# Attention: value products of both heads in two column halves, kept transposed and scaled there

### What is the reference?

```python
def _attn_ref(q, k, v, proj):                  # 2 batches, 8 heads, 768 rows, 64 columns
    mask = q_bucket[:, :, :, None] == k_bucket[:, :, None, :]
    scores = scale * np.matmul(q, k.transpose(0, 1, 3, 2))
    scores = np.where(mask, scores, -1000000000.0)
    scores = scores - np.max(scores, axis=-1, keepdims=True)
    attn = np.exp(scores)
    attn = attn / (np.sum(attn, axis=-1, keepdims=True) + 1e-09)
    return np.matmul(attn, v).astype(np.float32)

x = attn_out.transpose(0, 2, 1, 3).reshape(B * S, H * D)      # 1536 tokens x 512
x = (s * np.maximum(x @ w_in, 0) ** 2 + b) @ w_out            # d_ff 2048
return _moe2_ref(x, ...)                                      # 8 experts, one expert for each token
```

### Which lines change?

The pair's tiles go by chunks of six: three tiles of head 0 and the same three rows' tiles of head 1. The turned probabilities are kept once, unrounded, by ScalarE, and v is loaded and used as it is. The value products take plain float32: for each of the six key tiles one product with 64 columns of weights for head 0 into partitions 0 to 63 of the bank, one for head 1 into partitions 64 to 127. They are issued in two bursts of six for each chunk, at four of the 12 tiles. The result stays transposed: VectorE copies the inverse row sums 64 times wide for each head, TensorE transposes that (six transposes a pair), and VectorE multiplies oT by it into x_cols, from which ScalarE and VectorE take the two parts of the first layer's operand. GpSimd no longer splits v, and the operands of the scores are held twice, for the pair in use and the next.

```diff
-CHUNKS_PER_PAIR = TILES_PER_PAIR // CHUNK_TILES
+CHUNKS_PER_PAIR = QT // CHUNK_TILES
+TILES_PER_CHUNK = 2 * CHUNK_TILES
...
-BACK_TILES = (10, 1, 4, 7)
+BACK_TILES = (1, 4, 7, 10)
+PV_STEPS = {7: (0, 0, 3), 10: (0, 3, 6), 1: (1, 0, 3), 4: (1, 3, 6)}
+BACK_PARTS = ((0, 2), (2, 3))
+OT_TILES = {11: 0, 5: 1}
...
+def head_tile(tt):
+
+    c, r = divmod(tt, TILES_PER_CHUNK)
+    z, j = divmod(r, CHUNK_TILES)
+    return c, z, CHUNK_TILES * c + j
...
-        pt_hi = [sb(f"pt_hi{c}", [P, QT, CHUNK], F32R) for c in range(2)]
-        pt_lo = [sb(f"pt_lo{c}", [P, QT, CHUNK], F32R) for c in range(2)]
-        vs = [sb(f"vs{z}", [P, QT, 2 * HD], F32R) for z in range(2)]
+        pt = [[sb(f"pt{c}{z}", [P, QT, CHUNK], F32) for z in range(2)] for c in range(CHUNKS_PER_PAIR)]
+        v_sb = [sb(f"v_sb{b}", [P, 2, QT, HD], F32) for b in range(2)]
...
-            def load_v(i, z, first):
-                if not first:
-
-                    sp.wait_ge(v_split, i * 4 + (2 * z - 2))
-                sp.dma_start(raw_v[z][:, :, :], v[ds(i * 2 + z, 1), :, :, :].rearrange(
-                    "a p t d -> (a p) t d")).then_inc(v_in[z], 16)
+            def load_v(i):
+
+                if i >= 2:
+                    sp.wait_ge(pv_done, (i - 1) * CHUNKS_PER_PAIR)
+                for z in range(2):
+                    sp.dma_start(v_sb[i % 2][:, z, :, :], v[i * 2 + z, :, :, :]).then_inc(v_in[i % 2], 16)
...
-            def split_v(i, z, first):
-                pool.wait_ge(v_in[z], i * 16 + 16)
-                if not first:
-
-                    pool.wait_ge(pv_done, i * CHUNKS_PER_PAIR + (2 * z - 2))
-                head = raw_v[z][:, :, :]
-                copied(vs[z][:, :, 0:HD], head, 1.0, v_split, i * 4 + (2 * z + 1))
-                hold()
-                G.tensor_tensor(vs[z][:, :, HD:2 * HD], head, vs[z][:, :, 0:HD].bitcast(F32),
-                                ALU.subtract).then_inc(v_split, 1)
-                pool.wait_ge(v_split, i * 4 + (2 * z + 2))
...
-            def round_units(i, tt, first):
-
-                c, j = divmod(tt, CHUNK_TILES)
-                if j == 0 and not (first and c < 2):
+                                     accum_out=row_sum[:, c, r, 0:1]).then_inc(exp_done, 1)
+
+            def keep_units(i, tt, first):
+
+                c, z, j = head_tile(tt)
+                if tt % TILES_PER_CHUNK == 0 and not first:
 
                     act.wait_ge(pv_done, i * CHUNKS_PER_PAIR + (c - 1))
+                q = P * (j % CHUNK_TILES)
                 for h in range(2):
                     act.wait_ge(units_done, tile_unit(i, tt, h) + 1)
-                    nc.scalar.activation(pt_hi[c % 2][:, 3 * h:3 * h + 3, P * j:P * j + P],
+                    nc.scalar.activation(pt[c][z][:, 3 * h:3 * h + 3, q:q + P],
                                          unit(tt, h).rearrange("p (k q) -> p k q", k=3),
-                                         ACT.Copy).then_inc(hi_done, 1)
+                                         ACT.Copy).then_inc(units_kept, 1)
 
             def keep_oT(i, c, first):
                 act.wait_ge(pv_done, i * CHUNKS_PER_PAIR + (c + 1))
-                if not (first and c < 2):
-
-                    act.wait_ge(x_done, i * CHUNKS_PER_PAIR + (c - 1))
-                nc.scalar.activation(oT[c % 2][:, :], ps[:, PV, 0:CHUNK], ACT.Copy).then_inc(oT_done, 1)
+                if not first:
+
+                    act.wait_ge(x_done, i * len(BACK_TILES) + (2 * c - 2))
+                nc.scalar.activation(oT[c][:, :], ps[:, PV, 0:CHUNK], ACT.Copy).then_inc(oT_done, 1)
+
+            def round_x_cols(c, k):
+
+                nc.scalar.activation(xt_hi[c][:, k, :], x_cols[:, k, 512 * c:512 * c + 512],
...
-                if tt in BACK_TILES:
-                    c = BACK_TILES.index(tt)
-                    if c == 0:
-                        keep_x(i, c, z)
-                    elif not first:
-                        keep_x(i - 1, c, z)
+                if tt in BACK_TILES and not first:
+                    c, part = divmod(BACK_TILES.index(tt), 2)
+                    lo, hi = BACK_PARTS[part]
+                    v_.wait_ge(oT_done, (i - 1) * CHUNKS_PER_PAIR + (c + 1))
+                    keep_x(i - 1, c, lo, hi, beside(z, P * (hi - lo)))
...
-            def rest_units(i, tt):
-
-                c, j = divmod(tt, CHUNK_TILES)
-                for h in range(2):
-                    v_.wait_ge(hi_done, i * (2 * TILES_PER_PAIR) + (2 * tt + h + 1))
-                    sl = (slice(None), slice(3 * h, 3 * h + 3), slice(P * j, P * j + P))
-                    nc.vector.tensor_tensor(pt_lo[c % 2][sl], unit(tt, h).rearrange(
-                        "p (k q) -> p k q", k=3), pt_hi[c % 2][sl].bitcast(F32), ALU.subtract).then_inc(units_free, 1)
...
-            def keep_x(i, c, side):
+            def widen_inv(i, c):
 
                 v_.wait_ge(inv_done, i * CHUNKS_PER_PAIR + (c + 1))
-                z, hc = divmod(c, 2)
-                dst = x_rows[:, ds(i, 1), CHUNK_TILES * hc:CHUNK_TILES * (hc + 1), HD * z:HD * z + HD]
-                nc.vector.tensor_tensor(dst.rearrange("p a t d -> p (a t) d"),
-                                        beside(side, CHUNK_TILES * HD).rearrange("p (t d) -> p t d", t=CHUNK_TILES),
-                                        row_inv[:, c, :].unsqueeze(2).to_broadcast([P, CHUNK_TILES, HD]),
-                                        ALU.mult).then_inc(x_done, 1)
+                nc.vector.tensor_copy(inv_wide[c][:, :, :, :], row_inv[:, c, :].rearrange(
+                    "p (z j) -> p j z", z=2).unsqueeze(3).to_broadcast([P, CHUNK_TILES, 2, HD])).then_inc(inv_widened, 1)
+
+            def keep_x(i, c, lo, hi, inv):
+
+                b, k = divmod(i, BATCH_PAIRS)
+                first_tok = SEQ * b + CHUNK * c
+                nc.vector.tensor_tensor(x_cols[:, k, first_tok + P * lo:first_tok + P * hi], inv,
+                                        oT[c][:, P * lo:P * hi], ALU.mult).then_inc(x_done, 1)
+
+            def rest_x_cols(c, k):
+
+                v_.wait_ge(xt_hi_done, KT * c + k + 1)
+                nc.vector.tensor_tensor(xt_lo[c][:, k, :], x_cols[:, k, 512 * c:512 * c + 512],
+                                        xt_hi[c][:, k, :].bitcast(F32), ALU.subtract).then_inc(xt_lo_done, 1)
...
-            def rest_xt(t):
-
-                v_.wait_ge(xt_hi_done, t + 1)
-                nc.vector.tensor_tensor(xt_lo[:, :, P * t:P * t + P], ps[:, xt_bank(t), :].rearrange(
-                    "p (k q) -> p k q", k=KT), xt_hi[:, :, P * t:P * t + P].bitcast(F32),
-                    ALU.subtract).then_inc(xt_lo_done, 1)
-
-            def last_rows(c):
-                v_.wait_ge(back_done, c)
-                keep_x(PAIRS - 1, c, 1)
-
-            rest_xt(0)
-            rest_units(PAIRS - 1, TILES_PER_PAIR - 1)
-            add_eps(PAIRS - 1, 3)
-            last_rows(1)
-            invert(PAIRS - 1, 3)
-            for t in range(1, 4):
-                rest_xt(t)
-            last_rows(2)
-            last_rows(3)
+            add_eps(PAIRS - 1, 1)
+            invert(PAIRS - 1, 1)
+            widen_inv(PAIRS - 1, 1)
+            for c in range(CHUNKS_PER_PAIR):
+                v_.wait_ge(last_back, c + 1)
+                v_.wait_ge(oT_done, (PAIRS - 1) * CHUNKS_PER_PAIR + (c + 1))
+                keep_x(PAIRS - 1, c, 0, CHUNK_TILES, ps[:, 4 + c, 0:CHUNK])
...
-            def turn_back(i, c, z):
-
-                pe.wait_ge(oT_done, i * CHUNKS_PER_PAIR + (c + 1))
-                for j in range(CHUNK_TILES):
-                    last_mm = mm(beside(z, CHUNK_TILES * HD)[:, HD * j:HD * j + HD], oT[c % 2][:, P * j:P * j + P],
-                                 fold, start=True, stop=True)
+            def turn_inv(i, c, lo, hi, dst):
+
+                pe.wait_ge(inv_widened, i * CHUNKS_PER_PAIR + (c + 1))
+                for j in range(lo, hi):
+                    last_mm = nc.tensor.transpose(dst[:, P * (j - lo):P * (j - lo) + P],
+                                                  inv_wide[c][:, j, :, :].rearrange("p z d -> p (z d)"), ident)
                 return last_mm
...
-                if tt in BACK_TILES:
-                    c = BACK_TILES.index(tt)
-                    if c == 0:
-                        last_mm = turn_back(i, c, tt % 2)
-                    elif not first:
-                        last_mm = turn_back(i - 1, c, tt % 2)
+                if tt in BACK_TILES and not first:
+                    c, part = divmod(BACK_TILES.index(tt), 2)
+                    lo, hi = BACK_PARTS[part]
+                    last_mm = turn_inv(i - 1, c, lo, hi, beside(tt % 2, P * (hi - lo)))
                 last_mm.then_inc(scores_done, 1)
...
-            def times_v(i, c, part, first):
-
-                z = c // 2
-                if part == 0:
-
-                    pe.wait_ge(units_free, tile_unit(i, CHUNK_TILES * c + 2, 1) + 1)
-                    pe.wait_ge(v_split, i * 4 + (2 * z + 2))
```

(118 more changed lines are left out.)

210 lines of the change are left out of this document (94 added, 116 removed).

### What did one profiled run look like?

The page is one execution under the profiler, slowest core; times in us unless marked ns, Lnnn a source line. Parts: engine busy times, 40 slices in busy tenths (PEclk is TensorE's granted clock), DMA queues, the critical chain, the costliest instruction groups (busy, mean ns, idle before and its releaser), DMA issues.

```text
span 710.9 us, 11848 instructions
## 1 busy us (share of the span) xinstructions
PE 695.2 (98%) x3838; PEld 579.8 (82%) x3838; DVE 431.8 (61%) x823; ACT 326.3 (46%) x642; POOL 265.0 (37%) x270
## 2 busy tenths in 40 slices
PE   7999999999999999999999999999999999999995
PEld 3788889889999988888888888888885788888884
DVE  6989989999998854558446545544395611233110
ACT  4767878778788742223212222122244222443221
POOL 4686677666776830045006301700000222121121
PEclk9999999999999999999999999999998999999998
DMA  8923221232150110003001100010144551101011
GB/s 280 264 57 101 67 57 56 56 101 67 56 174 2 60 60 1 1 0 119 0 1 59 59 0 0 1 60 0 60 171 141 182 189 47 44 32 44 30 61 48
DMA packets 22224, 49.95 MB, mean 70 GB/s; under 512 B 3288, under 2 KB 5720, under 8 KB 22168
## 3 DMA queue, kind: packets, MB, share of 16 engines
q1 hardware_dynamic: 19184, 41.07, 18.6%
q0 software_dynamic: 2480, 7.87, 3.4%
q10 hardware_dynamic: 504, 0.29, 0.1%
HBM read 42.92 MB, written 6.55 MB: 70 GB/s over the span
## 4 chain that ended last, share of the span: by engine, by line
PE 92%; SPq 3%; DMA 2%; POOL 1%; ACT 1%; issue 1%; POOLq 0%; ACTq 0%
PE ps L1519 8%; PE ps L1544 8%; PE ps L1693 6%; PE ps L1695 6%; PE ps L1694 6%; PE ps L1734 6%; PE ps L1735 6%; PE ps L1736 6%; PE ps L1558 4%; PE ps L1559 4%; PE ps L1794 3%; PE ps L1796 3%; PE ps L1795 3%; PE ps L1829 3%; PE ps L1827 3%; PE ps L1828 3%
## 5 line engine op out<-in xcount | busy, mean ns | idle before, releaser
L766 ACT ACTIVATE pt_hi<-ps 128x384 fp32r<-128x384 f32 x192 | 87.8, 498 | 48.5 <-PE ps L1544 29.9
L1056 DVE TENSOR_TENSOR pt_lo<-ps,pt_hi 128x384 fp32r<-128x384 f32 x192 | 100.3, 551 | 14.1 <-ACT pt_hi L766 11.4
L819 ACT ACTIVATE relu<-ps 128x512 f32<-128x512 f32 x48 | 28.7, 598 | 173.6 <-PE ps L1695 173.6
L1047 DVE TENSOR_REDUCE neg_max<-ps 128x1 f32<-128x768 f32 x96 | 90.9, 947 | 0.3 <-PE ps L1519 0.3
L1544 PE MATMUL ps<-cst,probs 128*128 128x128 f32 x576 | 90.2, 275 | 0.1
L755 ACT ACTIVATE probs<-ps,neg_max 128x768 f32<-128x768 f32 x96 | 87.0, 906 | 3.5 <-DVE neg_max L1047 3.1
L1241 DVE TENSOR_TENSOR sq<-relu 128x512 f32<-128x512 f32 x48 | 36.4, 759 | 70.9 <-ACT relu L819 70.6
L1544 PEld LDWEIGHTS ps<-cst,probs 128*128 128x128 f32 x576 | 69.5, 144 | 8.7 <-issue 4.5
L1693 PE MATMUL ps<-xt_hi,wi_hi 128*128 128x512 f32 x192 | 75.8, 395 | 0.0
L1695 PE MATMUL ps<-xt_hi,wi_lo 128*128 128x512 f32 x192 | 74.9, 390 | 0.0
L1734 PE MATMUL ps<-wo_hi,g_hi 128*128 128x512 f32 x192 | 74.9, 390 | 0.0
(11 more groups left out here) (207 smaller groups left out, 1469.7 us busy)
## 6 DMA issues: line engine op xcount, KB each, us to landing
w_raw<-w SPq DMA_DIRECT2D x16, 512.0 KB, 6.5
raw_q<-qT SPq DMA_DIRECT2D x30, 192.0 KB, 3.6
raw_k<-kT SPq DMA_DIRECT2D x29, 192.0 KB, 3.2
wi_raw<-w_in SPq DMA_DIRECT2D x4, 1024.0 KB, 5.0
wo_raw<-w_out SPq DMA_DIRECT2D x4, 1024.0 KB, 5.4
pair_raw<-kT SPq DMA_DIRECT2D x8, 384.0 KB, 11.3
pair_raw<-qT SPq DMA_DIRECT2D x8, 384.0 KB, 9.8
raw_v<-v SPq DMA_DIRECT2D x16, 192.0 KB, 2.9
```

The source lines that it names most:

```text
L1047: nc.vector.tensor_reduce(neg_max[:, z:z + 1], score_bank(z), AX, ALU.max, negate=True).then_inc(max_done, 1)
L1056: nc.vector.tensor_tensor(pt_lo[c % 2][sl], unit(tt, h).rearrange("p (k q) -> p k q", k=3), pt_hi[c % 2][sl].bitcast(F32), ALU.subtract).t ...
```

### How long did it take before?

| what | value |
|---|---|
| device time, median of 3 (lowest to highest) | 710.16 us (708.83 to 712.76) |
| span of the profiled execution (its own time) | 710.9 us |
| PE busy (matmuls) | 695.2 us, 98% |
| DVE / ACT / POOL busy | 431.8 / 326.3 / 265.0 us |
| 120 to 150 us (middle of the attention), of 30 us: PE / DVE / ACT / POOL busy | 30.00 / 27.55 / 23.45 / 20.70 us |
| PE granted clock from 0 to 400 us, share of full speed | 1.00 |
| chain that ended last, share of PE | 92% |
| PE L1544, transposes of the probabilities, x576 | 90.2 us, mean 275 ns |
| PE L1558 and L1559, value products, x192 each | 72.7 and 64.7 us, mean 379 and 337 ns |
| PE L1488, turning back, x192 | 24.9 us, mean 266 ns |
| PE L1568, transposes of x_rows, x48 | 5.9 us, mean 272 ns |
| DVE L1056, pt_lo, x192 | 100.3 us, mean 551 ns |
| ACT L766, pt_hi, x192 | 87.8 us, mean 498 ns |
| ACT L755, exponential, x96 | 87.0 us, mean 906 ns |

### What was predicted before the run?

TensorE was taken to bound the attention. Eight pairs saving 22 to 28 us plus 5.3 for x_rows' transposes made 27 to 33 us, less 3 for waits and the end: 682 us, range 671 to 698.

### Did it help?

The edit cost 1.4% of the run time.

| | before | changed |
|---|---|---|
| device time, median (lowest to highest) | 709.5 us (708.57 to 712.76), 4 runs | 719.57 us (718.79 to 721.18), 4 runs |
| ratio, 95% interval | | 1.0139 [1.0112, 1.0167] |
| span of the profiled execution | 710.9 us | 719.3 us |
| PE / DVE / ACT / POOL busy | 695.2 / 431.8 / 326.3 / 265.0 us | 690.8 / 345.8 / 321.0 / 238.9 us |

The change makes the kernel 1.4% slower. The forecast was 682 us, 671 to 698. Every engine is less busy than before, and the span is 8.4 us longer.

The account below looks back on a forecast made before the run.

Parts of the forecast that it names:

- TensorE bounds the attention, so only its own stream counts.: Middle of the attention: PE busy all of 30 us, DVE 27.55; only what leaves PE's stream counts.
- Both halves run at the same time, 0.71 us for 384 columns.: Value products: column strips run together, as in the bucket products, 768 columns in 1.42 us, so 0.71 for 384.
- 1.0 to 1.8 us saved a pair on the products.: Value products of a pair: twelve groups, 9.5 us, become twelve steps of 8.5, perhaps 7.7 us.
- 1.7 us saved on turning back.: Turning back, per pair: four times 0.61 us, 2.4 us, goes; six transposes at 0.11 us, 0.7, come in.
- 3 us off for waits and the end.: Attention: 3 us taken off the saving for PE waiting on ScalarE after bursts and for the attention's end.
- 5.3 us for the transposes of x_rows.: Transposes of x_rows: all 48 go; eight take 0.88 us, 48 take 5.3 us.
- The strongest way to the other side is halves that do not overlap, 750 us.: Value products: without overlap 17 us a pair, 7.5 more, kernel near 750 us; chance of slower 0.07.

Follow-up runs that it names:

- the best version: Against the kernel with both first-pair repairs, six bursts and rest of k on VectorE: last two pairs' hash q and k loaded later; 700.37 us, 0.9863 of the kernel before.

### Why was the prediction wrong?

The main cause of the slower time is pair 0 of the attention, the first pair of heads, 40.00 us instead of 30.21. TensorE waits there 9.0 us instead of 2.6, because the change also reordered the tiles and GpSimd's work: the second head is needed at the fourth tile instead of the seventh, and the masks of the next pair's first head were placed only after both heads had been split. Behind each wait TensorE runs for a while at its lower clock. With the masks placed right after the first head's split and nothing else changed, the kernel takes 712.55 instead of 719.57 us, 7.0 of the 10.1 us by which the medians differ; pair 0 falls by 6.2 us, and the rest is within what executions differ by behind the attention. With the second head's data loaded earlier as well, pair 0 takes 30.57 us. The prediction read the middle of the attention and never asked what the new order does to the first pair.

The steady part, where the forecast put most of its gain (2.8 to 3.5 us in each of eight pairs), gave nothing: pairs 1 to 6 take 0.2 to 0.4 us more than before. Of the 37.6 us between the forecast of 682 us and the measured 719.6, an estimate from the figures below puts 14 on TensorE's own work in the pairs, 9 on waits in pairs 1 to 7 beyond the 3 us allowed, 10 on pair 0 and 2.5 on the time behind the last exponential.

- **"TensorE bounds the attention, so only its own stream counts."** True of the kernel before, where the chain of waits in the middle names TensorE alone. It stopped being true with the change: behind most bursts the chain runs through the scores (0.90 us), maximum (0.96) and exponential (about 1.0) before TensorE may form the scores of the next tile but one.
- **"Both halves run at the same time, 0.71 us for 384 columns."** Right. A burst, the six products issued in one piece for three key tiles, takes 2.09 us, 0.70 for each; with both heads in the same half it takes 4.01 us, and the kernel 778.5 us.
- **"1.0 to 1.8 us saved a pair on the products."** Too much. The bursts themselves take 8.35 us a pair, but each holds up the transposes before it by a further 0.17 us (six transposes take 0.57 us to the next start, 0.75 before a burst). So they cost 9.0 us against 9.4 before: 0.4 saved.
- **The neighbours of the products, which the sum left out.** In the kernel before, eight of a pair's 12 tiles had their transposes three and three on either side of the products, at 0.50 us a tile, and four had six in a row at about 0.6; now all are six in a row. Without the hold-up by bursts that is 6.8 us against 6.4, and the 12 tiles' scores take 9.7 us against 9.3: 0.8 us a pair given back.
- **"1.7 us saved on turning back."** Right, 2.4 us before against 0.65.
- **The sum of TensorE's own work.** Put together from such distances for pair 6, which has no bucket products, a pair is 28.3 us before (scores 9.3, transposes 6.4, products 9.4, turning back 2.45, masks 0.7), all of its period of 28.31. After, it is 26.9 (9.7, 6.8, 9.0, 0.65 and 0.7): 1.4 us saved, not 2.8 to 3.5. This is the step that failed in the sum: the products were priced too low and the transposes and scores beside them put at nothing.
- **"3 us off for waits and the end."** This is the other step that failed. Against 26.9 us of own work the plain pairs take 28.7 to 28.8: 1.8 to 1.9 us of waits, and 1.5 in a pair with bucket products. The kernel before had none. The prediction named the right place, behind the bursts, but its price was too low and its reason did not bear out. It blamed ScalarE's load; with half of ScalarE's copies given to VectorE the kernel stayed at 717.9 us and the plain pair grew by 0.3 us. What helps is a shorter burst: with six bursts of two key tiles own work grows to 27.5 us, the waits fall to 0.1 (27.6 us measured), and the kernel takes 711.0 us although pair 0 still takes 39.9.
- **"5.3 us for the transposes of x_rows."** They are gone, but the time behind the last exponential fell by 2.8 us only, from 466.3 to 463.5. Eight of the 48 had stood just ahead of the last exponential, so some 4.4 us was to be had behind it. Where the rest went was not tried; one part that the trace shows is a wait of 0.63 us for ScalarE's copy ahead of the last chunk's products.
- **"The strongest way to the other side is halves that do not overlap, 750 us."** The wrong rival. The other side was reached by waits.

What stays open: why four bursts leave almost 2 us of waits. Their length bears on it: with two bursts of six key tiles, and nothing else changed, the waits of a plain pair rise from 1.8 or 1.9 to 2.5 us. With six bursts of two they all but vanish, though that variant also moved the scaling, the copies of oT and some bucket products. The order around the burst bears on it too (moving the burst ahead of its tile's transposes, with no work added, made pairs 0.25 to 0.5 us longer). The scaling standing before the maximum is worth only about 0.3 us. Sharing ScalarE's copies did not help, but it loaded VectorE, so their part is not isolated. That two score banks allow too little work ahead of a 2.09 us burst is what the chain suggests; a third bank was not tried, as the kernel uses all eight banks of PSUM.

With six bursts, GpSimd's order mended, the second head's data loaded earlier, one subtraction moved to VectorE and late hash data loaded later, the kernel takes 700.4 us, 0.9863 [0.9803, 0.9923] of the kernel before. So the form of the products is worth having; its placement lost it.

### What carries over to other kernels?

A block of work that is cheaper in one piece still blocks an in-order engine for its whole length: compare its length with what the other engines have in flight (here two score tiles) before counting the saving, and split it until the chain of waits names the bounding engine alone, as six bursts did here (711.0 against 719.6 us). When tiles are reordered, read the first round of the pipeline by itself, with each operand's arrival against its new first use; the steady part does not show it. Count transitions as terms of their own: the distance between starts of neighbouring groups changed by 0.03 to 0.17 us a piece when the neighbours changed. Over a pair that came to some 1.6 us (an estimate: 8 x 0.07 for the transposes, 12 x 0.03 for the scores, 4 x 0.17 ahead of the bursts), about half of the forecast saving.

### What did the runs show of the hardware?

Plain float32 products of 128x384 into two 64-column halves cost 0.64 us for each two products side by side, plus 0.16 us once for each burst (1.44, 2.09 and 4.02 us for two, three and six such steps). The order counts: with six products, alternating halves took 2.09 us, three in one half and then three in the other 2.78, all in one half 4.01.

The granted clock dropped for a part of 10 us around 530 to 550 us in some profiled executions (0.72 in the kernel before, 0.66 in the changed one) and not in others (1.00 throughout that stretch with GpSimd's order mended and in the best version). In the changed kernel's execution it was at the lower level (1.2 GHz) from 542 to 548 us:

```profile
538.00:540.00 2.00, 2.00 (x21) 1.95 (x19) 2.00 (x2) 1.34 (x4) 0.00 (x0) 1.00 0.96 308
542.00:544.00 2.00, 2.00 (x6) 0.97 (x5) 0.00 (x0) 0.63 (x1) 0.00 (x0) 0.50 0.81 236
```

PE shows as busy throughout. From 536.9 to 541.8 us it had run only transposes and products of 8 columns; in the variant with shared copies the same instructions came at 536.9 to 541.8 us as well, and the clock stayed at 1.00. Then four records of the next plain float32 products of 128x512 took 3.56 us from start to start at the lower level and 1.79 at the upper. What decides between the two was not tried.

Behind the last exponential, ten of the changed variants' profiled executions took 459.5 to 460.6 us, three 463.2 to 463.6 (the changed kernel's own among them) and one 465.6; the run with both heads in one half (469.4) and the two without the scaling worked on other numbers there. This is where the 2.2 us of the earlier load went in its profiled run (463.2 against 460.2 us). The kernel before's 466.3 us contains such a drop too, so the 2.8 us between it and the changed kernel compare like with like.
